# A fused attention, MoE and MLP kernel: scattering tokens in groups of three that wait for the landing of earlier groups

### What does this kernel compute?

```python
for t in range(S):                       # B, H, S, D = 4, 8, 768, 48
    y[:, :, t] = einsum('bhd,bhde->bhe', rt, state + u * kt (x) vt)
    state = wt[..., None] * state + kt (x) vt
x = y.transpose(0, 2, 1, 3).reshape(3072, 384)
# mixture: 8 experts, two for each token
noisy = x @ w_gate + log1p(exp(x @ w_noise)) * noise
top2, weights = ...                      # the two largest, softmax of both
out[mask] += weight * (relu(x[mask] @ w1[e]) @ w2[e])     # F = 1024
# dense layer, 2048 wide
h = out @ w_in
return (h - tanh(h)) @ w_out
```

### What was edited?

A group is now three scatters, for all batches. Before scatter `n` with `n % 3 == 0`, GpSimd waits until all scatters of the pair of batches that were issued so far have landed (the first scatter of batches 0 and 2 waits for none). The waits for masks are gone. The split around the router's part `noisy(1)` moves: 6 scatters of batch 0 stand ahead of it and 6 behind, where 8 and 4 stood.

```diff
-            def scatter(c, first, last, masks):
+            def scatter(c, first, last):
 
                 po.wait_ge(slots_ready, c + 1)
-                follow(po, A_masked, masks)
                 for n in range(first, last):
+                    if n % 3 == 0:
+                        follow(po, scattered[c // 2], 16 * ((c % 2) * 2 * JB + n))
                     j, kk = n // 2, n % 2
                     po.indirect_dma_start(out=xg, ...).then_inc(scattered[c // 2], 16)
...
             range_part(2)
-            scatter(0, 0, 4, 18)
-            scatter(0, 4, 8, 21)
+            scatter(0, 0, 6)
             noisy(1)
-            scatter(0, 8, 12, 23)
+            scatter(0, 6, 12)
             choices(1)
             finish(2)
             chosen(1)
             slots(1)
             range_part(3)
-            scatter(1, 0, 4, 28)
-            scatter(1, 4, 8, 30)
-            scatter(1, 8, 12, 31)
+            scatter(1, 0, 2 * JB)
             finish(3)
             for c in (2, 3):
-                scatter(c, 0, 2 * JB, 0)
+                scatter(c, 0, 2 * JB)
```

### What does the profiler show before the change?

The page is one execution under the profiler, slowest core; times in us unless marked ns, Lnnn a source line. Parts: engine busy times, 40 slices in busy tenths (PEclk is TensorE's granted clock), DMA queues, the critical chain, the costliest instruction groups (busy, mean ns, idle before and its releaser), DMA issues.

```text
span 1133.9 us, 24291 instructions
## 1 busy us (share of the span) xinstructions
PE 1076.4 (95%) x8744; PEld 1030.7 (91%) x8744; DVE 706.9 (62%) x924; ACT 546.6 (48%) x760; POOL 204.0 (18%) x323
## 2 busy tenths in 40 slices
PE   4887968999999999999999999899999999999998
PEld 3776857999999999999999999899999999999998
DVE  8978877689677777777777777443433434343433
ACT  4444423664576666666666666233232332323232
POOL 2108675168300000000000001301021020202010
PEclk8999889999999999999999999899999999999999
DMA  7645535799799888888898887202021020202020
GB/s 131 150 113 128 141 103 168 245 317 327 226 301 287 286 279 284 287 284 286 279 293 282 288 281 221 78 1 64 1 62 34 29 62 0 62 0 62 0 62 21
DMA packets 121068, 185.00 MB, mean 163 GB/s; under 512 B 12176, under 2 KB 84112, under 8 KB 121008
## 3 DMA queue, kind: packets, MB, share of 16 engines
q1 hardware_dynamic: 106016, 152.44, 44.1%
q0 software_dynamic: 6528, 20.06, 5.3%
q10 hardware_dynamic: 8464, 11.70, 3.0%
HBM read 156.85 MB, written 27.33 MB: 162 GB/s over the span
## 4 chain that ended last, share of the span: by engine, by line
PE 79%; DVE 8%; POOL 5%; issue 3%; ACT 2%; DMA 2%; SPq 0%; ACTq 0%; POOLq 0%; DVEq 0%
PE ps L844 6%; PE ps L845 6%; PE ps L846 6%; PE ps L862 6%; PE ps L863 6%; PE ps L864 6%; PE ps L777 6%; PE ps L779 6%; PE ps L778 6%; PE ps L733 4%; PE ps L734 4%; PE ps L735 4%; DVE w_lo L1522 2%; PE ps L753 2%; PE ps L752 2%
## 5 line engine op out<-in xcount | busy, mean ns | idle before, releaser
L1522 DVE TENSOR_TENSOR w_lo<-w_raw,w_hi 128x1536 fp32r<-128x1536 f32 x140 | 243.1, 1754 | 57.0 <-ACT w_hi L900 56.8
L900 ACT ACTIVATE w_hi<-w_raw 128x1536 fp32r<-128x1536 f32 x140 | 205.0, 1486 | 47.9 <-PE ps L779 46.8
L1944 POOL DMA_INDIRECT yy<-yg,slot_g x54 | 54.2, 1003 | 734.6 <-DVE w_lo L1522 406.9
L1522 DVE TENSOR_TENSOR gg<-ps,th 128x768 f32<-128x768 f32 x64 | 61.3, 957 | 169.6 <-ACT th L1138 169.6
L777 PE MATMUL ps<-w_hi,h_hi 128*128 128x384 f32 x440 | 150.5, 342 | 0.0
L779 PE MATMUL ps<-w_hi,h_lo 128*128 128x384 f32 x440 | 147.2, 335 | 0.0
L778 PE MATMUL ps<-w_lo,h_hi 128*128 128x384 f32 x440 | 147.2, 334 | 0.0
L733 PE MATMUL ps<-xT_hi,w_hi 128*128 128x256 f32 x480 | 138.2, 288 | 1.6 <-ACT xT_hi L900 1.6
L734 PE MATMUL ps<-xT_lo,w_hi 128*128 128x256 f32 x480 | 136.5, 284 | 0.0
L735 PE MATMUL ps<-xT_hi,w_lo 128*128 128x256 f32 x480 | 136.4, 284 | 0.0
L862 PE MATMUL ps<-wout_hi,g_hi 128*128 128x384 f32 x384 | 130.5, 340 | 0.0
(11 more groups left out here) (284 smaller groups left out, 2049.6 us busy)
## 6 DMA issues: line engine op xcount, KB each, us to landing
w_raw<-in_moe_w SPq DMA_DIRECT2D x140, 768.0 KB, 6.1
xt_in<-xg SPq DMA_DIRECT2D x20, 384.0 KB, 4.7
yg<-y_out ACTq DMA_DIRECT2D x20, 384.0 KB, 6.3
klin<-in_k_cols SPq DMA_DIRECT2D x32, 144.0 KB, 3.8
v_nat<-in_v_pairs SPq DMA_DIRECT2D x16, 288.0 KB, 3.5
out<-o_out SPq DMA_DIRECT2D x8, 576.0 KB, 4.1
wz<-in_w_cols SPq DMA_DIRECT2D x30, 144.0 KB, 3.6
rlin<-in_r_cols SPq DMA_DIRECT2D x28, 144.0 KB, 3.9
```

The lines of the kernel that those rows point to most:

```text
L900: nc.scalar.activation(dst, src, ACT.Copy).then_inc(s, 1)
L1522: vec.tensor_tensor(dst, a, b, ALU.subtract).then_inc(s, 1)
```

### How long did it take before?

| What | Value |
|---|---|
| time, median of 3 runs | 1130.5 us (1129.73 to 1139.55) |
| time of the profiled execution | 1135.76 us |
| its span in the trace | 1133.9 us |
| TensorE matmul (PE) busy | 1076.4 us, 95% |
| VectorE (DVE) busy | 706.9 us, 62% |
| ScalarE (ACT) busy | 546.6 us, 48% |
| GpSimd (POOL) busy | 204.0 us, 18% |
| chain that ended last | PE 79%, DVE 8%, POOL 5%, issue 3%, ACT 2%, DMA 2% |

### What did the forecast say?

The prediction took GpSimd's order of work, through batch 1's counts and last scatter to the first expert matmul, as on the path. About 13 us early plus 5 late, 18 in all, gave 1148 us, range 1138 to 1162.

### Did it help?

The kernel now needs 1.8% more time.

The changed kernel took 1156.26 us (median of 10 runs, 1149.76 to 1161.93), the kernel before 1135.43 us beside it (10 runs, 1129.73 to 1144.01). The ratio is 1.0177, with a 95% interval of 1.0141 to 1.0213: about 20 us slower. The profiled execution of the changed kernel took 1150.6 us, with a span of 1148.8 us, 14.9 us above the span before. A single execution varies by some us, so the text takes lengths within one trace and leaves totals to the ratios. 2 us of it came about from 112 to 125 us, where the granted clock was 0.83 in place of 0.61.

A forecast was written before the change was run, and what follows sets the result against it.

The forecast's parts named there:

- The main cause: GpSimd's scatters, all batches: the change adds a round trip for every three scatters; slower by over 1% given 78%.
- The price of a wait: GpSimd before each group of three scatters: a wait for landings was estimated to cost 2 to 5 us.
- The forecast's own way to a smaller loss: Rival: landings near 3.2 us, VectorE undisturbed, early delay about 7 us, nothing late, 1138 us; within 1% given 18%.
- The early delay: Batches 0 and 1: first expert tile's tokens and matmul work 10 to 18 us later, about 13 in the sum.
- the counts: GpSimd's counts of batch 1: two more scatters behind `noisy(1)` and a wait put them and TensorE back 5 to 8 us.
- The late delay: Batches 2 and 3: overshoot past the slack, with GpSimd's row tables, adds 0 to 12 us, 5 in the sum.
- some 20 us of slack: From last scatter's start at 261.8 to its tokens' fetch at 284.81; moves with the first delay, absorbs most late waits.
- The seven waits there: GpSimd's scatters of batches 2 and 3: seven waits for landings, 15 to 35 us together.
- GpSimd's tables of rows: Made by GpSimd after the last scatter; counted with the overshoot in the late 0 to 12 us.
- The sum: Whole kernel: about 13 us early and 5 us late, 18 us in all.
- That little is made up later: TensorE after the early delay: little is recovered, as it is busy 35.00 of 35.00 us from 250 to 285 us.

### Why was the prediction right, and where its terms were off?

The forecast was 1148 us in a range of 1138 to 1162, slower by over 1% the likeliest. The measured time was 1156.26 us, 1.77% slower. Of the 8 us between the two, 5 lie in the kernel before, which took 1135.43 us beside it, where the forecast had started from 1130.5. The main cause is the one it named: at nearly every third scatter GpSimd waits until none is on its way any more, and the tiles that read the scattered tokens come later. In the trace of the changed kernel it stands 51.7 us in 12 such waits; with these waits taken out and all else of the change kept, the kernel was only 0.44% slower than before (interval 0.19 to 0.69%), and with the waits kept but one group of three allowed on its way, 0.22% (-0.06 to 0.49%).

- The price of a wait, forecast as 2 to 5 us: the 12 in which GpSimd stood took 4.3 us in the mean (51.7 by 12), 7.2 at the longest, near the upper end. It was not one price: the three within batch 1 took 8.4 us, 2.8 a time, and the seven of batches 2 and 3 33.3 us, 4.8 a time; the DMA engines were 0.41 busy in the first stretch (173 to 200 us) and 0.83 in the second (228 to 300 us). The forecast's own way to a smaller loss, all landings near 3.2 us with the shorter queue, came for batch 1, where the four on the chain of waits took 2.96 to 4.46 us, but not for batches 2 and 3, where the median went from 5.7 to 5.0 us only. By the Trainium skill, "DMA: Bandwidth & Descriptors", section "Anatomy of one DMA — SWDGE (gpsimd) path", a DMA issued by GpSimd takes about 2.0 us plus its bytes over 436 thousand a us, an estimate of 2.45 us for the 196,608 bytes of one scatter. The trace comes near it with its fastest landing, 2.6 us, and not with the median of 5.0 in batches 2 and 3, which decides there.
- The early delay, that of the first expert tile behind the scatters of batches 0 and 1, forecast as 10 to 18 us and set at about 13 in the sum: 10.2 us, the low end. TensorE's wait for the router's counts of batch 1 grew from 6.0 to 9.6 us and that for the first tile's tokens from 1.4 to 8.0. (By the clock of the traces the first tile starts only 6.8 us later, since this execution had run 3.4 us ahead before it came to these waits.) With the landing waits in batches 0 and 1 alone the first tile started 9.9 us later (208.21 in place of 198.34), and the kernel was 0.80% slower (0.45 to 1.15%).
- The term over-sized in it was the counts, forecast to come 5 to 8 us later: TensorE waited 3.6 us longer for them. 2 of these come also with the landing waits taken out (8.0 us of wait), with two more scatters of batch 0 between the noisy part of the router and the counts. GpSimd did reach its choice of batch 1's experts late, 7.4 us later in the run with landing waits in batches 0 and 1 alone (157.93 in place of 150.53), but then it made the choice in 9.4 us in place of 13.4. In the kernel before VectorE had worked beside it up to 159.4 us; here it stopped at 159.2. That the instructions of GpSimd are shorter because VectorE stands is not shown by a run of its own.
- The late delay, that of the sixth tile behind the scatters of batches 2 and 3, forecast as 0 to 12 us with 5 in the sum, as what some 20 us of slack leave over: the mechanism held, and the sizes came out partly by luck. The slack was 15.9 us and not 20, as the last scatter of the kernel before landed 7.1 us after its start at 261.8, and its tokens were fetched at 284.81. But in the changed kernel the last landing took 3.3 us, which the sum did not have either. The seven waits there, forecast as 15 to 35 us, took 33.3 us, and GpSimd's tables of rows behind them, part of the forecast, cost TensorE nothing that shows. From the first of the 24 scatters to the last landing it was 70.5 us (228.36 to 298.87) in place of 48.1, 22.4 more; less 15.9 this leaves 6.5 us, and the sixth tile's transposes came 6.5 us later than the first tile's 6.8 explain (302.74 in place of 289.40). With waits in groups of three in batches 2 and 3 alone it was 75.1 us, 27.0 more; less 15.9 this leaves 11.1, the fetch came 12.2 us later, and the kernel was 1.46% slower (1.07 to 1.84%). With groups of six there it was 63.2 us, 15.1 more, less than the slack, and the time stayed within the measurement (ratio 1.0017, 0.9985 to 1.0048).
- The sum, 18 us, against about 20 measured (16 to 24): the traces show 10.2 early, 6.5 late, and some 2.3 for the lower clock after the stop at the sixth tile, told at the end, which the sum did not have: 19.0 in all. So an early term 3 us too large and a late one some 4 us too small (6.5 and 2.3 in place of 5) made up for one another, and that the total came out so close is luck in part. The span of the profiled execution grew by 14.9 us only, since that execution had run 3.4 us ahead. Why the late scatters took 72.5 us from first to last start alone and 67.1 us in the whole change is open; both single costs together, 2.26%, exceed the whole, 1.77%, within wide intervals.
- That little is made up later was right: behind the sixth tile TensorE is busy 99.72 of 100 us from 400 to 500 us, as it was before (99.63), and keeps the delay to the end.

### What carries over to other kernels?

A wait for the landing of everything issued turns a stream of DMAs into round trips; if a limit on what is in flight is wanted, let a group wait for the group before the last, which cost 0.22% here in place of 1.77%. Here this was done with two semaphores in turn, one for each group in flight. The Trainium skill, "DMA: Bandwidth & Descriptors", section "Why a DMA increments its semaphore by 16 and not by 1", says that a count over two DMAs on one semaphore doesn't tell which has landed; no run here shows it. Before pricing a longer stretch off the critical path, take its slack from the trace, as last landing against first use, and look up the landing of that very transfer (7.1 us here, where the median was 5.7): with 15.9 us of slack, 15.1 us more were free, and of 27.0 us more about 12 came through (11.1 by the slack).

### What did the runs show of the hardware?

Here a stop of TensorE cost more than its length. After the 6.92 us that it stood before the sixth tile, the granted clock was down to about half. Windows of the kernel after (length; busy time of PE, PEld, DVE, ACT, POOL; granted clock; DMA share and GB/s):

```profile
303.00:308.00 5.00, 5.00 (x20) 5.00 (x20) 2.37 (x3) 2.24 (x3) 4.25 (x9) 0.54 0.40 136
308.00:313.00 5.00, 5.00 (x31) 4.42 (x30) 2.02 (x3) 1.49 (x1) 4.33 (x8) 1.00 0.04 4
```

The same matmuls, on the chain there, show how long it lasted (start, us, what):

```profile
304.28 0.32 PE ps L777
...
307.16 0.32 PE ps L777
307.48 0.26 PE ps L778
307.74 0.17 PE ps L779
```

They stood 0.32 us each on the chain while the clock was low and 0.17 us after. Ten of them at 0.15 us more and one at 0.09 make about 1.6 us; the six transposes ahead of them took 1.54 us in place of 0.88, so some 2.3 us in all. Of the two levels of the clock, 1.2 and 2.4 GHz, 0.54 is near the lower and 1.00 is the upper. With waits in batches 2 and 3 alone, TensorE stood 11.4 us there, and the granted clock was 0.59 from 300 to 305 us and 1.00 from 305 to 310. In the kernel before, where it stood 1.1 us at this tile, the clock was 1.00 from 285 to 295 us.

GpSimd's vector instructions took longer beside a working VectorE. The same two instructions of the choice of experts, kernel before, with VectorE at work up to 159.4 us, and kernel after, with VectorE standing since 156.0 us (start, us, what):

```profile
156.38 0.99 POOL L1853 TENSOR_TENSOR t<-t,kf 128x42 f32<-128x42 f32 x1
157.46 1.75 POOL L1854 TENSOR_TENSOR t<-t,kf 128x42 f32<-128x42 f32 x1
...
158.75 0.28 POOL L1853 TENSOR_TENSOR t<-t,kf 128x42 f32<-128x42 f32 x1
159.11 0.28 POOL L1854 TENSOR_TENSOR t<-t,kf 128x42 f32<-128x42 f32 x1
```

No run here took VectorE away alone, so this shows that the two go together, and not the cause.
